# Strassen's scheme for the second matrix of a gated MLP, its weights streamed from DRAM

**Trace summary.** The page is one execution under the profiler, slowest core; times in us unless marked ns, Lnnn a source line. Parts: engine busy times, 40 slices in busy tenths (PEclk is TensorE's granted clock), DMA queues, the critical chain, the costliest instruction groups (busy, mean ns, idle before and its releaser), DMA issues.

```text
span 1519.8 us, 26726 instructions
## 1 busy us (share of the span) xinstructions
PE 1494.6 (98%) x10520; PEld 1345.9 (89%) x10520; DVE 745.7 (49%) x1583; ACT 726.9 (48%) x1561; POOL 560.4 (37%) x669
## 2 busy tenths in 40 slices
PE   5999999999999999999999999999999999999999
PEld 3898988988989898999999999898998989998997
DVE  3576565666556665566733442352343334234222
ACT  3544334343343433333455565565565556556544
POOL 1542332323334132233344444343343434334342
PEclk8999999999999999999999999999999999999999
DMA  9535344434525353234183453335245335425331
GB/s 329 171 120 197 133 138 146 168 130 139 177 101 177 121 185 111 98 121 155 50 287 125 142 184 122 122 132 194 97 138 188 123 120 185 140 98 175 110 126 62
DMA packets 138619, 221.66 MB, mean 146 GB/s; under 512 B 11520, under 2 KB 99584, under 8 KB 138496
## 3 DMA queue, kind: packets, MB, share of 16 engines
q1 hardware_dynamic: 111424, 133.71, 25.8%
q0 software_dynamic: 27072, 86.26, 17.5%
HBM read 186.38 MB, written 33.55 MB: 145 GB/s over the span
## 4 chain that ended last, share of the span: by engine, by line
PE 97%; DVE 1%; ACT 1%; DMA 0%; issue 0%; POOL 0%; SPq 0%; DVEq 0%; ACTq 0%
PE bank L483 90%; PE bank L567 3%; PE bank L497 1%; PE bank L534 1%; PE bank L517 1%; DVE g_lo L846 1%; PE bank L506 1%; PE bank L555 1%; PE bank L544 1%; DMA k_in<-kT 0%; ACT g_hi L699 0%; DMA out<-o_sb 0%; POOL a L955 0%; DVE a L827 0%; DVE stat L824 0%
## 5 line engine op out<-in xcount | busy, mean ns | idle before, releaser
L1005 POOL TENSOR_TENSOR g3l<-g3l_raw,g3h 128x384 fp32r<-128x384 f32 x192 | 198.8, 1036 | 434.0 <-ACT g3h L765 433.9
L916 DVE TENSOR_TENSOR total<-bank,kept 128x384 f32<-128x384 f32 x192 | 106.8, 556 | 464.5 <-PE bank L483 238.3
L972 POOL TENSOR_TENSOR yl<-yl_raw,yh 128x288 fp32r<-128x288 f32 x192 | 154.7, 806 | 431.8 <-ACT yh L718 431.8
L483 PE MATMUL bank<-yh,woh 128*128 128x288 f32 x768 | 238.6, 311 | 0.0
L713 ACT ACTIVATE yl_raw<-bank 128x288 f32<-128x288 f32 x192 | 78.8, 410 | 325.0 <-PE bank L483 325.0
L483 PE MATMUL bank<-a_hi,g_hi 128*128 128x288 f32 x768 | 229.2, 298 | 0.0
L483 PE MATMUL bank<-xh,wi_hi 128*128 128x384 f32 x672 | 226.3, 337 | 1.0 <-DVE total L916 1.0
L483 PE MATMUL bank<-a_hi,g_lo 128*128 128x288 f32 x768 | 226.8, 295 | 0.0
L483 PE MATMUL bank<-a_lo,g_hi 128*128 128x288 f32 x768 | 226.7, 295 | 0.0
L483 PE MATMUL bank<-wo3h,g3l 128*128 128x512 f32 x576 | 226.7, 394 | 0.0
L483 PE MATMUL bank<-xl,wi_hi 128*128 128x384 f32 x672 | 226.5, 337 | 0.0
(11 more groups left out here) (89 smaller groups left out, 2632.5 us busy)
## 6 DMA issues: line engine op xcount, KB each, us to landing
w_raw<-w_gate SPq DMA_DIRECT2D x48, 512.0 KB, 3.5
w_raw<-w_val SPq DMA_DIRECT2D x48, 512.0 KB, 4.8
wi_hi<-w_scratch POOLq DMA_DIRECT2D x47, 512.0 KB, 4.0
wi_lo<-w_scratch POOLq DMA_DIRECT2D x47, 512.0 KB, 4.7
wi_hi<-w_scratch POOLq DMA_DIRECT2D x47, 384.0 KB, 5.5
wi_lo<-w_scratch POOLq DMA_DIRECT2D x47, 384.0 KB, 6.0
k_in<-kT SPq DMA_DIRECT2D x16, 576.0 KB, 5.9
q_in<-qT SPq DMA_DIRECT2D x16, 576.0 KB, 7.4
```

The lines of the kernel that those rows point to most:

```text
L483: done = e.matmul(out, a, b, start=first and c == 0, stop=last and c == n - 1, skip_group_check=again)
L916: e.tensor_tensor(total[t % 2][:, :], sums[k != 1][:, 0:TT], kept[(0, 2, 1, 3)[k]][:, :], ALU.add).then_inc(sems["sum"], 1)
L972: e.tensor_tensor(yl[s % YH][:, :], y[s % YH][:, :], yh[s % YH][:, :].bitcast(F32), ALU.subtract).then_inc(sems["yl"], 1)
L1005: e.tensor_tensor(gl[t % GR][:, :], ramp_raw[t % GR][:, :], gh[t % GR][:, :].bitcast(F32), ALU.subtract).then_inc(sems["gl"], 1)
```

**Old kernel.**

| what | before |
|---|---|
| median of 3 runs | 1522.05 us (1521.87 to 1522.16) |
| profiled execution, its own time | 1521.82 us |
| its span in the trace | 1519.8 us |
| TensorE busy | 1494.6 us, 98% |
| VectorE, ScalarE, GpSimd busy | 745.7, 726.9, 560.4 us |
| VectorE from 235 to 900 us | 396.05 of 665 us |
| DMA | 221.66 MB, mean 146 GB/s |
| chain that ended last | TensorE 97% |

**Reference program.**

```python
# batch 8, heads 8, seq 576, head_dim 64, 32 packed queries
p_packed = sm_attn(p, k, v)
x = sm_attn(q, p_packed, p_packed)             # -> (4608, 512)

# gated MLP: w_gate, w_val (512, 1536), w_out (1536, 512)
g = x @ w_gate
x3 = (g / (1 + exp(-g)) * (x @ w_val)) @ w_out

# second MLP: w_in (512, 2048), w_out2 (2048, 512)
h = x3 @ w_in
out = where(h >= 1, h, where(h <= -1, 0, (h + 1) ** 2 / 4)) @ w_out2
```

**Modification.**

`w_out` is taken in three chunks of 512 rows. For each chunk and batch, the product of a 512 x 512 weight block and 512 x 576 hidden values is done as seven products of halves (256 x 256 with 256 x 288), where eight were done. VectorE makes the mixed hidden values (`mix_y`), and adds each product to `x3` (`fold`); some products go on in the accumulator of an earlier one. A tile of hidden values is now 256 x 288. The products of a chunk are set behind slots 7, 10, 11, 12, 13, 14 and 15, counted from the chunk's first. The 21 mixed and cut weight tiles (512 KB each) are made in the first batch and the start of the second, written to DRAM, and later loaded back into a ring of eight by DMAs that GpSimd issues. In the first batch the third group of tokens is turned after the first slot, and the second group is normed before the first build. Tiles have other places in SBUF.

```diff
-AHEAD = 3
-YH = AHEAD + 2
+CHUNK = 2 * PERCHUNK
+CHUNKS = SLOTS // CHUNK
+NY = B * CHUNKS
+PRODUCTS_Y = ("P1", "P2", "P5", "P6", "P3", "P7", "P4")
+AT_Y = {"P1": 7, "P2": 10, "P5": 11, "P6": 12, "P3": 13, "P7": 14, "P4": 15}
+NY_W = 7 * CHUNKS
+RING_Y = 8
...
     def head(self):
-        put("load_wo", 0)
+        put("load_wy_raw", 0)
         self.load_w()
-        for n in range(1, 4):
-            put("load_wo", n)
...
         stage("scores2", 0, 0), stage("scores2", 0, 1)
+        put("mix_wy", 0)
         put("load_q", 1)
         stage("back", 0, 0)
         stage("exp2", 0, 0), stage("back", 0, 1)
-        stage("exp2", 0, 1), stage("back", 0, 2)
-        stage("norm2", 0, 0), stage("exp2", 0, 2), stage("norm2", 0, 1), stage("turn2", 0, 0)
+        stage("exp2", 0, 1), stage("norm2", 0, 0), stage("norm2", 0, 1)
         self.build()
-        stage("norm2", 0, 2), stage("turn2", 0, 1)
+        stage("back", 0, 2), stage("turn2", 0, 0), stage("exp2", 0, 2), stage("norm2", 0, 2), stage("turn2", 0, 1)
         put("cut_a", 0, 0)
-        stage("turn2", 0, 2)
-        put("cut_a", 0, 1)
-        put("cut_wo", 0)
...
     def plan(self, r):
...
         if r == 0:
-            for f in range(1, FT):
-                at[f - 1].append(("cut_wo", f))
-            at[5].append(("load_wo", 4))
-            at[7].append(("load_wo", 5))
+            at[0][:0] = ("turn2", 0, 2), ("cut_a", 0, 1)
+            for n, slot in enumerate((1, 2, 3, 4, 5, 6, 7, 10, 11, 15, 16, 17, 18, 19, 20, 21, 23)):
+                at[slot].append(("cut_wy", n))
+            at[9].append(("load_wy_raw", 1))
+            at[14].insert(0, ("mix_wy", 1))
+            at[19].append(("load_wy_raw", 2))
+            at[22].append(("mix_wy", 2))
+        if r == 1:
+            for n, slot in enumerate((0, 1, 2, 3)):
+                at[slot].insert(0, ("cut_wy", 17 + n))
...
+    def multiply_y(self, g, c):
+        i = 7 * g + c
+        self.put("product_y", g, c)
+        self.put("fold", g, c)
+        self.late += [("load_wy", i + RING_Y)] if NY_W <= i + RING_Y < 7 * NY else []
...
+    def after_hidden(self, s):
...
+        if e == 3 and g < NY:
+            self.put("mix_y", g, 0)
+        if e == 4:
+            self.put("cut_y", g, 0)
+        if e == 7:
+            for k in (1, 2, 3):
+                self.put("mix_y", g, k)
+        if g and e < 3:
+            for c in range(2 * e + 1, 2 * e + 3):
+                self.put("cut_y", g - 1, c)
...
# TensorE
-                    for m in range(KM):
-                        if u == 0:
-                            q.wait_ge("x3_added", KM * (chunk_n - 1) + m + 1)
-                        cols = slice(m * P, (m + 1) * P)
-                        done = three(acc[m][:, 0:HALF], [(woh[:, f, cols], wol[:, f, cols], yh[s % YH][:, :],
-                                                          yl[s % YH][:, :])], u == 0, u == NJ - 1)
...
+                    for d in range(2):
...
+                        ps = acc[d if product in ("P1", "P6", "P7") else 2 + d]
+                        cols = slice(d * P, (d + 1) * P)
+                        more = product in ("P6", "P7", "P3")
+                        three(ps[:, 0:HALF], [(w[:, 0, k, cols], w[:, 1, k, cols], yh[c][:, k, :], yl[c][:, k, :])
+                                              for k in range(NJ)], not more, True, more).then_inc(sems["product_y"], 1)
...
# VectorE
+                elif name == "mix_y":
+                    g, k = args
+                    if g:
+                        q.wait_ge("product_y", multiplied(g - 1, (2, 3, 6, 5)[k]))
+                    q.wait_ge("y_ready", CHUNK * g + (8 if k else 4))
...
+                    e.tensor_tensor(y[to][:, :, :], of[:, :, :], less[:, :, :], ALU.subtract
+                                    ).then_inc(sems["mixed_y"], 1)
...
# GpSimd
+                elif name == "load_wy":
+                    i, = args
+                    q.wait_ge("product_y", multiplied((i - RING_Y) // 7, (i - RING_Y) % 7))
+                    if i - RING_Y < NY_W:
+                        stored_wy(q, i - RING_Y)
+                    stored_wy(q, i % NY_W)
+                    e.dma_start(wy[i % RING_Y][:, :, :, :], wy_dram[i % NY_W].bitcast(F32R)
+                                ).then_inc(sems[f"wy_in{i % RING_Y}"], 16)
```

More of the change, by code:

```diff
@@ L190, in round @@
             self.put("hidden", s, banks=(("silu", s + 1), ("y_ready", s + 1)))
[L191 to L195, removed]
+            self.after_hidden(s)
             for name, *args in at[slot]:
@@ L202, in round @@
                     self.put(name, *args)
[L203 to L213, removed]
+            for g, c in self.multiplied_at(s):
+                self.multiply_y(g, c)
     def product(self, q, name):
@@ L254, in ramp @@
                 self.put("load_wo3", q + 2)
-            if q == 0:
-                self.project(self.left[0], self.unsent)
-            elif (q - 1) % NPAIR:
+            if q and (q - 1) % NPAIR:
                 self.unit(q - 1, 0)
@@ L261, in ramp @@
             self.put("sum", q, 0)
+            if q == 0:
+                self.after_hidden(NY * CHUNK + 1)
+                self.multiply_y(NY - 1, 1)
             self.product(q, "P6")
@@ L286, in ramp @@
             else:
[L287 to L291, removed]
+                self.multiply_y(NY - 1, 4)
+                self.multiply_y(NY - 1, 5)
             self.product(q, "P3")
@@ L299, in ramp @@
                 self.unit(q - 1, 3)
+            else:
+                self.multiply_y(NY - 1, 6)
+                self.after_hidden(NY * CHUNK + 3)
+                for n in range(1, 3):
+                    self.put("load_wo3", n)
         q = PAIRS - 1
@@ L352, in program @@
         one, two = gated_mem, attention_mem
-        x3 = [right(f"x3_{n}", [P, KM, HALF], F32, two) for n in (3, 2, 1, 0)][::-1]
-        two.enter_context(nc.sbuf_tensor("upper_rest", [P, 760], F32, side="right"))
+        wy_raw = right("wy_raw", [P, 2 * NJ, DM], F32, two)
+        wi_raw = right("wi_raw", [P, 2, KM, P], F32, two)
+        a2 = [right(f"a2{n}", [P, 2 * H, M], F32, two) for n in range(2)]
+        x3 = [right(f"x3_{n}", [P, KM, HALF], F32, two) for n in range(3)]
+        y12 = right("y12", [P, NJ, HALF], F32, two)
+        two.enter_context(nc.sbuf_tensor("upper_rest", [P, 56], F32, side="right"))
         k_in = right("k_in", [P, NP, S], F32, two)
@@ L360, in program @@
         s2T = [right(f"s2T{n}", [P, S], F32, two) for n in range(2)]
-        a2 = [right(f"a2{n}", [P, 2 * H, M], F32, two) for n in range(3)]
+        a2.append(right("a22", [P, 2 * H, M], F32, two))
         ident = sb("ident", [P, P], F32, one)
@@ L375, in program @@
                 tiles.append(x)
[L376 to L380, removed]
+        wy_mix, wy = ring_pair("wy", RING_Y, [P, 2, 2, 2 * P], one)
+        yh = ring("yh", 7, [P, NJ, HALF], F32R, one)
+        y, yl = ring_pair("yl", 7, [P, NJ, HALF], one)
+        y_of = y[0], y12, y[1], y[4]
         banks = [ctx.enter_context(nc.psum_tensor(f"bank{k}", [P, BANK], F32)) for k in range(NBANK + KM)]
@@ L384, in program @@
         gated_mem.close()
-        o_sb = [right(f"o_sb{n}", [P, BANK]) for n in range(NO)]
-        right("behind_o_sb", [P, 256])
+        x12 = right("x12", [P, 2, TT])
         kept = [right(f"kept{n}", [P, TT]) for n in range(4)]
         total, root = ([right(f"{name}{n}", [P, TT]) for n in range(2)] for name in ("total", "root"))
+        right("over_o_sb", [P, 256])
+        o_sb = [right(f"o_sb{n}", [P, BANK]) for n in range(NO)]
+        right("under_o_sb", [P, 2040])
         x_raw, xl = [[x] for x in right_pair("xl0", [P, 7, 2, TT])]
@@ L393, in program @@
         wi_lo.append(sb("wi_lo1", [P, 7, 2, P], F32R))
[L394 to L398, removed]
+        gh = ring("g3h", 4, [P, TT], F32R)
+        g_pairs = [sb_pair(f"g3l{n}", [P, TT]) for n in range(4)]
+        sb("under_wo3", [P, 408])
+        woh3 = [sb("wo3h0", [P, 2, DM], F32R)]
+        wo3_pairs = [sb_pair("wo3l0", [P, 2, DM])]
+        gh += [sb(f"g3h{n}", [P, TT], F32R) for n in range(4, GR)]
+        ramp_raw, gl = zip(*g_pairs, *[sb_pair(f"g3l{n}", [P, TT]) for n in range(4, GR)])
+        woh3 += [sb(f"wo3h{n}", [P, 2, DM], F32R) for n in range(1, NPAIR)]
+        wo3_raw, wol3 = zip(*wo3_pairs, *[sb_pair(f"wo3l{n}", [P, 2, DM]) for n in range(1, NPAIR)])
         for tiles, x in zip((x_raw, xl), sb_pair("xl1", [P, 7, 2, TT])):
@@ L446, in first_wo3_free, with place_x3, x3_sent, multiplied @@
             q.wait_ge("y_ready", (B - 1) * SLOTS)
-        def x3_sent(q, *slots):
-            for n in slots:
-                q.wait_ge(f"x3_{n}", 16 * (B * HALVES // NX3))
+        def place_x3(r, h):
+            return (2, r + 1) if h else (r % 2, r // 2 + 1)
+        def x3_sent(q):
+            for n, times in enumerate((B // 2, B // 2, B)):
+                q.wait_ge(f"x3_{n}", 16 * times)
+        def multiplied(g, c, d=1):
+            return 2 * (7 * g + c) + d + 1
```

(92 more changed lines are left out.)

177 lines of the change are left out of this document (103 added, 74 removed), and 5 rows, old and new, of the table SEMS.

**After the run.** Slower: a run takes 2.3% more time than it did.

| what | before | after |
|---|---|---|
| median | 1521.96 us (4 runs) | 1556.59 us (4 runs, 1555.32 to 1558.69) |
| ratio | | 1.0229, 95% interval 1.0211 to 1.0247 |
| profiled execution, span | 1521.82, 1519.8 us | 1555.48, 1553.6 us |
| TensorE matmuls, busy | 10520, 1494.6 us | 10232, 1485.1 us |
| VectorE, ScalarE, GpSimd busy | 745.7, 726.9, 560.4 us | 812.2, 783.7, 734.9 us |

The account below looks back on a forecast made before the run. TensorE, busy for 1494.6 of 1519.8 us, was taken to set the end, so a matmul taken away counts in full unless a new wait opens. The sum was 1522 - 85 - 3 - 2 + 4 = 1436 us, range 1427 to 1453.

Parts of the forecast that it names:

- 288 x 0.295 = 85 us go: TensorE, second matrix over 24 chunks: 288 fewer matmuls at 294 to 295 ns each take away 85 us.
- a chunk of "about 50 us": VectorE: four added subtractions cost at most 4 us in a chunk of about 50 us, where it is busy 60%.
- a product of "3.5 us": VectorE's queue: the subtractions hold the silu steps up to one product, 3.5 us; the banks reach further.
- the other terms: Besides the matmuls: 3 us less handover waits, 2 us less before the first hidden slot, 4 us lost in the first batch.
- expected to lose 4 us: First batch: mixing the first weights may hold VectorE, and ScalarE waits for raw weights twice; 4 us lost in all.
- The way to the other side: Every chunk's end: VectorE waits for P4, TensorE loses 4 us, 24 times: 96 us, giving 1532 us; slower overall had 0.02.
- longer than the 7 us of P4 and P1: Chunk's end: the loss on TensorE's banks needs VectorE's hold to exceed two products, P4 and P1, 7 us.
- the stream fits: About 77 MB of streamed weights fit, since each stream has a whole chunk's lead.
- The head's 2 us: Before the first hidden slot: the third group's transposes now come after the slot, which saves about 2 us.
- The 3 us for handover waits: TensorE, first matmul of a slot's group: of some 12 us of handover waits about 3 us may go.

**Why the prediction was wrong.**

It forecast 1436 us and the kernel takes 1556.6 us. Of the 120.6 us between, 47.3 us are a saving that was never there (85 us forecast, 37.7 us to be had); the rest is time that the new order lost and the forecast did not have. The main cause of the slowdown is the preparation of the 21 weight tiles, nearly all of it inside the first batch: with the tiles after the eighth neither loaded, made nor streamed, the kernel took 1526.7 us, 29.9 us less, and leaving out the stream alone changed nothing (1556.4 us in one run). The second is VectorE's work in each later round, with the lower clock that follows the waits for it: with its mixes of hidden values cut short in four of these rounds and most of a fifth, the kernel took 1544.4 us, 12.2 us less. Both together gave 1516.3 us, below the 1521.2 us of the kernel before in the same runs. Four steps of the prediction are judged here.

**The price of a matmul was wrong, and with it the whole scale.** The step was "288 x 0.295 = 85 us go". 295 ns is how long one matmul is in flight; the next one starts long before its end. The timeline of TensorE in the kernel before (start us, us):

```profile
300.94 0.29 PE L483 MATMUL bank<-yh,woh 128*128 128x288 f32 x1
301.07 0.29 PE L483 MATMUL bank<-yl,woh 128*128 128x288 f32 x1
301.20 0.29 PE L483 MATMUL bank<-yh,wol 128*128 128x288 f32 x1
```

From start to start it is 0.13 us (in the whole timeline of this group, 1.31 us for ten matmuls, from the start at 300.68 to that at 301.99), so 288 x 0.131 = 37.7 us could go, not 85. The page before had a warning: its twelve large groups of matmuls list 225 to 239 us of busy time each, some 2,730 us together, on an engine that is busy for 1494.6 us. Durations that overlap can't be prices. The Trainium skill warns of a neighbouring figure, TensorE's busy time, for the same reason: "matmul busy time (the `TensorMatrix` row) is a bad metric for how close a kernel is to roofline, because matmuls are pipelined" (Trainium Kernel Development and Optimization, section Performance Expectations); this trace agrees, with 0.29 us in flight at a pace of 0.13 us. The same scale is in the prediction's other figures: a chunk of "about 50 us", where a round of 92 us has three, 31 us each; a product of "3.5 us", where 12 matmuls take 1.6 us; and so every cushion is about twice too long. With the right price the other terms would have forecast 1483 us: still faster, so this step alone did not turn the sign.

**The first batch was expected to lose 4 us, and lost 37.** ScalarE's two waits for raw weights were seen, their length was not: 10.5 and 17.2 us. The load for the longer one could not be issued before GpSimd had cut fourteen tiles, then stood 6 us in SyncE's queue, behind a load that waited for GpSimd too, and landed 8.9 us after it was issued. All that time the tanh steps stood behind the cut in ScalarE's queue, and TensorE stalled; the two waits cost it 6.2 and 13.6 us. In all it was idle for 27.5 of the first round's 115.7 us, and the granted clock was at its lower level for 37 us of the round, idle time among them, so that the matmuls that were left took about 10 us more. With the two raw loads left out alone the round took 100.1 us and the kernel 18.9 us less; with the mixing, cutting and storing of the thirteen later tiles gone too, the round took 89.1 us. That is still 10 us more than the 78.7 us that 108 fewer matmuls should have left; no run took these apart.

**The way to the other side was named, and given too little weight.** It was that VectorE is held at every chunk's end, where two slots follow without a product, and that TensorE loses 4 us there each time, 24 times. It happens once in a round, at the third chunk's start, where the softmax adds to the three mixes and four sums; there TensorE waits for the silu of slot 16 and for a step of the softmax, 0.7 and 1.6 us, and then runs on at the lower clock. In a round that is 2.4 us of waits and 2.0 us of longer matmuls; the forecast had no term for the clock. Six rounds lost 27.6 us of the 28.3 us that their 216 fewer matmuls are worth. The condition that was to exclude it was that the hold must be "longer than the 7 us of P4 and P1", two products; at 0.131 us a matmul these take 3.1 us, and in the fifth round 5.75 us of VectorE's queue lay between the silu steps of slots 15 and 16, from the first of the three mixes (483.84) to the silu of slot 16 (489.59). When the softmax was moved out of the way, these waits went and longer ones came, on GpSimd or VectorE; with the mixes shortened in their places, four of these rounds fell from 92.0 to 89.7 us, at the full clock. So it is shown that VectorE's mixes cost these rounds about half of their saving, 2.3 of 4.7 us, in good part by way of the clock; that they do so at this one spot is read from the waits, since the mixes were short in the whole round. Some 2 us were still missing in such a round, in which TensorE waited 1.3 and 0.5 us at the same spot.

**The rest.** That the stream fits was right: without it the fourth to the seventh round took what they took with it. The head's 2 us came (2.1), though in other kernels with the same head it took from 34.7 to 36.8 us, against 37.5 before, so that the trace tells this only roughly. The 3 us for handover waits can't be told from the trace. The eighth round lost 3.2 us, of which TensorE waited 2.0 us for sums on VectorE; no run took that apart.

**What to carry to other kernels.**

Price a matmul from start to start in the timeline, and check a group's sum against the engine's busy time before using its mean. When a change makes the bound engine faster, list what each queue holds in order at the tightest place, not its busy share: VectorE was busy for 70% of a round and still late where three mixes, four sums and the softmax met. A one-time preparation must not stand in the queue of an engine whose next step feeds TensorE, unless its data is sure to have landed.

**What the runs showed of the hardware.**

A stretch at the lower clock cost a later round 1.2 to 1.5 us. In the kernel with the softmax moved and its norming later still (1560.1 us), the fourth, fifth and sixth round have the same three waits of TensorE (2.7, 0.6 and 0.4 us) and the same 3.8 us of idle time, and take 91.3, 92.8 and 94.0 us; only the granted clock differs, 1.00, 0.98 and 0.96 in the mean, and with it the busy time of TensorE:

```profile
339.10:430.40 91.30, 87.54 (x815) 78.44 (x814) 65.59 (x142) 42.68 (x94) 50.83 (x51) 1.00 0.85 269
430.40:523.20 92.80, 89.04 (x819) 79.95 (x821) 65.55 (x142) 42.78 (x94) 50.80 (x51) 0.98 0.82 265
523.20:617.20 94.00, 90.24 (x812) 81.14 (x811) 65.66 (x142) 42.71 (x94) 50.86 (x51) 0.96 0.81 261
```

So the lower clock does not come after every such stall: with the softmax only moved TensorE was idle for 4.7 us of the fifth round, and the clock stayed at 1.00. The Trainium skill (TensorE: Matmul & The Clock Gate, section HAM oscillation — how this bites in real kernels) describes a TensorE that falls back to its lower clock after waits, over and over; here it fell once in each of the rounds two to seven, at 0.98 in the mean.

The second MLP, in which the change touches the start, the order of some loads, waits and the places of tiles in SBUF, is slower by 0.6%: from the last product of the first MLP to the end it takes 749.7 us before and 754.2 us after, with as many matmuls but for six, at the full clock in both, and so it was in every kernel made from the changed one. TensorE does not wait longer for it (idle for 4.4 us before, 3.4 us after): the matmuls themselves follow one another more slowly, busy for 745.3 us before and 750.8 us after. Why is open; no run had the old places.
